# A gated recurrence with two routed expert layers: quadrant inner products, reordered output matmuls, and the first scaling on another engine

### Which function is being tuned?

```python
for t in range(S):                      # B, H, S, D = 4, 8, 768, 40
    kt, vt, rt = (k[:, :, t], v[:, :, t], r[:, :, t])
    wt, at, bt = (w[:, :, t], a[:, :, t], b[:, :, t])
    y[:, :, t] = np.einsum('bhd,bhde->bhe', rt, state)
    Sa = np.einsum('bhde,bhe->bhd', state, at)
    state_decay = state * wt[:, :, None, :] - np.einsum('bhd,bhe->bhde', Sa, bt)
    state = state_decay + np.einsum('bhd,bhe->bhde', vt, kt)
...
logits = x @ w_gate                     # x: 3072 x 320, twice with other weights
expert = argmax(logits)
out = gate * (relu(x @ w1[expert]) @ w2[expert])
```

### What does the change do?

The inner products of even chunks are made by 64 matmuls with 64 rows and 64 columns of weights, in place of 32 with 128 columns. The outputs of a chunk are split: the part from the state stays, the part from M goes behind the solved U when the slot's even chunk is processed. The turn of y goes behind the solved U of the odd chunk. VectorE scales a, b and k of set 0 in place of GpSimd, and GpSimd clears `rvm` and `ZV` in place of VectorE. The router's part of x is copied before the two parts of x itself. `WARM` goes from 11 to 9 for the first layer, `LAST_FILL` from 2 to 1.

```diff
--- before.py
+++ after.py
@@ -65,8 +65,8 @@
 TABLES_IN = 16 * 2
 STEP_EXP, STEP_ONEHOT, STEP_SIG = 2, 6, 8
 AHEAD = 3
-WARM = 11
-SOLVED_FILL, LAST_FILL, FETCH_FILL = 5, 2, 3
+WARM = (9, 11)
+SOLVED_FILL, LAST_FILL, FETCH_FILL = 5, 1, 3
 BLK = 16
 NBLK = C // BLK
 SPLIT = BLK // 2
@@ -600,7 +600,8 @@
             nc.gpsimd.memset(T_T[:, :], 0.0).then_inc(cleared, 1)
             nc.gpsimd.memset(Z_diag, 0.0).then_inc(z_cleared, 1)
             nc.gpsimd.memset(D_nat[:, :], 0.0).then_inc(d_cleared, 1)
-            nc.gpsimd.memset(UV_even, 0.0).then_inc(cleared, 1)
+            for t in (UV_even, rvm[:, :], ZV[:, :]):
+                nc.gpsimd.memset(t, 0.0).then_inc(cleared, 1)
             pool.wait_ge(ag_cleared, 1)
 
             def heads(t):
@@ -654,16 +655,15 @@
                 nat_set, gram_set = j + 1, j + 2
                 nats, grams = live_sets(nat_set, gram_set)
                 if grams:
-                    if gram_set == 0:
-                        scale_first(0)
                     if nats and nat_set:
                         pool.wait_ge(solve_step, SOLVE_STEPS * (nat_set + 1))
                     if gram_set >= 2:
                         pool.wait_ge(r_ready, 2 * gram_set - 3)
-                    scale_a(2 * gram_set + 1)
-                    pool.wait_ge(bk_landed[gram_set % 2], 128 * (gram_set // 2 + 1))
-                    for u in (2 * gram_set, 2 * gram_set + 1):
-                        scale_bk(u)
+                    if gram_set:
+                        scale_a(2 * gram_set + 1)
+                        pool.wait_ge(bk_landed[gram_set % 2], 128 * (gram_set // 2 + 1))
+                        for u in (2 * gram_set, 2 * gram_set + 1):
+                            scale_bk(u)
                 if nats:
                     mask_gk(2 * nat_set)
                 if grams:
@@ -795,14 +795,13 @@
                 act.wait_ge(x_ready, k + 1)
                 if k >= 2:
                     act.wait_ge(x_written[k % 2], 32 * (k // 2))
-                t, s = set_of(k)
-                for b in range(2):
-                    copy(x_stage[:, k % 2, b, :].rearrange("p (a o d) -> p a o d", a=NPAIR, o=2),
-                         pair[2][:, b, :].rearrange("p (a o d) -> p a o d", a=NPAIR, o=2)[:, :, :, 0:D], x_copied)
                 if k >= 2:
                     act.wait_ge(lg_summed, k - 1)
                 copy(lg_parts[:, k % 2],
                      pair[2][:, :, :].rearrange("p b (a t) -> p b a t", t=P)[:, :, :, D:D + 2 * E], x_copied)
+                for b in range(2):
+                    copy(x_stage[:, k % 2, b, :].rearrange("p (a o d) -> p a o d", a=NPAIR, o=2),
+                         pair[2][:, b, :].rearrange("p (a o d) -> p a o d", a=NPAIR, o=2)[:, :, :, 0:D], x_copied)
 
             def write_x(k):
                 act.wait_ge(x_copied, 3 * (k + 1))
@@ -1096,13 +1095,19 @@
                     for a in range(NPAIR):
                         at = (b * NPAIR + a) * C
                         rt = slice(c * C, (c + 1) * C)
-                        for o in range(2):
+                        for role in range(2 * (c == 0)):
+                            for o in range(2):
+                                q = half_rows(o)
+                                last = mm(pair[2][half_rows(o ^ role), o, at:at + C],
+                                          UV_in[k % 2][q, b, a, c, role ^ o, :],
+                                          r_in[k % 2][q, b, a, rt], start=True, stop=True)
+                        for o in range(2 * (c == 1)):
                             q = half_rows(o)
                             last = mm(pair[2][:, o, at:at + C], UV_in[k % 2][q, b, a, c].rearrange("p r t -> p (r t)"),
                                       r_in[k % 2][q, b, a, rt], start=True, stop=True)
                 last.then_inc(m_ready, 1)
 
-            def outputs(u):
+            def outputs_old(u):
                 k, c = divmod(u, CC)
                 pe.wait_ge(nat_copied, u + 1)
                 pe.wait_ge(r_copied, min(u + 2, NU))
@@ -1114,6 +1119,8 @@
                         mm(bank[6][0:SPAN, at:at + C], S_nat[:, u % 2, b, a, 0:SPAN],
                            r_in[k % 2][:, b, a, c * C:(c + 1) * C], start=(a == 0 and b == 0), stop=False,
                            skip_group_check=True)
+
+            def outputs_new(u):
                 pe.wait_ge(m_masked, u + 1)
                 for b in range(2):
                     for a in range(NPAIR):
@@ -1163,24 +1170,28 @@
                         corner(j)
                     if c == 0:
                         if 0 <= u - 1 < NU:
-                            outputs(u - 1)
+                            outputs_old(u - 1)
                         if nats:
                             natural(u + CC)
                     else:
                         if nats:
                             natural(u + CC)
                         if 0 <= u - 1 < NU:
-                            outputs(u - 1)
+                            outputs_old(u - 1)
+                            outputs_new(u - 1)
                         if j == -1:
                             pe.wait_ge(router_in, 32)
                             pe.wait_ge(solve_step, SOLVE_STEPS)
                             fill(SOLVED_FILL)
                         if nats:
                             join_first(j + 1)
-                        if 0 < j <= NK:
-                            turn_y(j - 1)
                     if chain:
                         solved(u)
+                    if c == 0 and 0 <= u - 1 < NU:
+                        outputs_new(u - 1)
+                    if c == 1 and 0 < j <= NK:
+                        turn_y(j - 1)
+                    if chain:
                         if has_next(u):
                             state(u)
                     if u == NU - 1:
@@ -1200,7 +1211,7 @@
                     last = mm(view(n, E, NG), tab(name), onehot[:, :, :].rearrange("p t e -> p e t"),
                               start=True, stop=True)
                 last.then_inc(L["count_ready"][s], 1)
-                fill(WARM)
+                fill(WARM[s])
                 for g in range(NG):
                     if g % (NG // PARTS) == 0:
                         pe.wait_ge(L["place_set"][s], g // (NG // PARTS) + 1)
@@ -1281,8 +1292,6 @@
             dve.wait_ge(ones_set, 3)
 
             def clear_rest():
-                for t in (rvm, ZV):
-                    v.memset(t[:, :], 0.0).then_inc(cleared, 1)
                 v.memset(T_rows[:, :, :, :], 0.0).then_inc(rows_set, 1)
                 dve.wait_ge(tables_in, TABLES_IN)
                 dve.wait_ge(rows_set, 1)
@@ -1305,6 +1314,24 @@
                     dve.wait_ge(y_done, 2 * (k - 4) + 2)
                 v.tensor_tensor_scan(F_run[:, k % 4, :], w_in[:, 0:RUN * (C + 1)], start_at[:, :],
                                      0.0, ALU.mult, ALU.add).then_inc(f_scanned, 1)
+
+            def scale_set_0():
+                dve.wait_ge(f_scanned, 1)
+                dve.wait_ge(ag_cleared, 1)
+                dve.wait_ge(a_landed, 32)
+                for u in range(CC):
+                    for o in range(2):
+                        q = head_rows(o)
+                        v.tensor_tensor(
+                            AG[q, u, o].rearrange("p b a t -> p (b a) t"),
+                            a_in[q, :, :, u * C:(u + 1) * C].rearrange("p b a t -> p (b a) t"),
+                            fruns(0)[q, u::CC, 0:C], ALU.mult).then_inc(a_scaled, 1)
+                dve.wait_ge(bk_landed[0], 128)
+                for u in range(CC):
+                    both = bk_in[0].rearrange("p b a c r t -> p (b a) c r t")[:, :, u]
+                    ends = E_run[:, 0, 2:].rearrange("p (n t) -> p n t", t=C + 1)[:, u::CC, 0:C]
+                    v.tensor_tensor(both, both, ends.unsqueeze(2).to_broadcast([P, 2 * NPAIR, 2, C]), ALU.mult
+                                    ).then_inc(bk_scaled, 1)
 
             def solve_first(k):
                 if k == 0:
@@ -1401,6 +1428,7 @@
                 if loads:
                     decays(j + 3)
                 if j == SLOTS[0]:
+                    scale_set_0()
                     clear_rest()
                 if chain:
                     y_out(2 * j)
```

### What did one profiled run look like?

How to read it: one execution, slowest core, us unless ns; L and a number is a source line. 1 busy time by engine, 2 the same in 40 slices (tenths; PEclk the granted TensorE clock), 3 DMA queues, 4 the chain that set the end, 5 groups by cost and what they waited for, 6 DMA issues and landing times.

```text
span 1189.2 us, 36969 instructions
## 1 busy us (share of the span) xinstructions
PE 1066.2 (90%) x16070; PEld 910.4 (77%) x16070; DVE 572.4 (48%) x864; ACT 421.2 (35%) x575; POOL 329.7 (28%) x279
## 2 busy tenths in 40 slices
PE   2489999899989899889999999997599999988997
PEld 1378888788878898758888888886378888866885
DVE  8555557856557552255677777768611111110111
ACT  0144444554444454314333333331033333323331
POOL 7343445434455310010222222222022222211220
PEclk7678899999999898989999999999799999988999
DMA  5244444454444432340333142331113133333000
GB/s 118 63 108 89 110 88 106 123 121 99 102 89 113 112 64 65 130 134 12 116 122 118 56 129 85 118 114 53 49 34 121 35 120 116 122 116 109 23 12 1
DMA packets 181906, 107.37 MB, mean 90 GB/s; under 512 B 136120, under 2 KB 164800, under 8 KB 181620
## 3 DMA queue, kind: packets, MB, share of 16 engines
q1 hardware_dynamic: 171600, 85.00, 27.5%
q0 software_dynamic: 6016, 16.05, 4.4%
q10 hardware_dynamic: 4132, 3.96, 1.0%
HBM read 87.51 MB, written 22.09 MB: 92 GB/s over the span
## 4 chain that ended last, share of the span: by engine, by line
PE 66%; SPq 16%; DMA 6%; DVE 4%; issue 4%; ACT 2%; POOL 1%; ACTq 0%; POOLq 0%; DVEq 0%
PE pair L1251 22%; PE pair L1232 19%; PE pair L1239 6%; SPq L423 5%; SPq L474 3%; SPq L455 3%; DMA t_dram<-T_rows 2%; PE pair L1219 2%; SPq L436 2%; PE pair L1101 2%; SPq L443 2%; PE bank L1114 2%; PE pair L1050 1%; SPq L483 1%; PE pair L1133 1%
## 5 line engine op out<-in xcount | busy, mean ns | idle before, releaser
L1251 PE MATMUL pair<-abk_own,H_nat 128*128 x992 | 277.8, 433 | 2.0 <-DVE S_nat L1537 1.7
L1232 PEld LDWEIGHTS pair<-H_nat,rvm 128*128 128x128 f32 x1984 | 237.5, 197 | 23.9 <-issue 12.5
L1232 PE MATMUL pair<-H_nat,rvm 128*128 128x128 f32 x1984 | 239.2, 281 | 12.7 <-issue 10.3
L1251 PEld LDWEIGHTS pair<-abk_own,H_nat 128*128 128x128 f32 x992 | 184.0, 190 | 71.8 <-issue 3.2
L722 ACT ACTIVATE rvm<-ring_own 128x2560 f32 x62 | 145.0, 2339 | 102.6 <-issue 80.4
L876 ACT ACTIVATE H_nat<-pair 128x512 f32<-128x512 f32 x62 | 37.0, 597 | 323.6 <-PE pair L1239 323.6
L1537 DVE TENSOR_SCALAR S_nat<-pair,gate_all 128x320 f32<-128x320 f32 x62 | 34.1, 551 | 206.2 <-PE pair L1251 206.2
L1530 DVE TENSOR_SCALAR H_nat<-pair 128x512 f32<-128x512 f32 x62 | 42.5, 686 | 167.3 <-PE pair L1239 152.0
L635 POOL TENSOR_SCALAR_AFFINE_SELECT AG<-AG 64x512 f32<-64x512 f32 x48 | 62.8, 1308 | 142.1 <-ACT AG L722 139.7
L703 POOL DMA_INDIRECT out<-S_nat,token_all x31 | 31.5, 1016 | 246.6 <-DVE S_nat L1537 238.6
L703 POOL DMA_INDIRECT between<-S_nat,token_all x31 | 33.9, 1094 | 233.8 <-DVE S_nat L1548 225.7
(11 more groups left out here) (142 smaller groups left out, 1448.2 us busy)
## 6 DMA issues: line engine op xcount, KB each, us to landing
abk_own<-w SPq DMA_DIRECT2D x16, 1280.0 KB, 8.7
ring_own<-w SPq DMA_DIRECT2D x16, 512.0 KB, 3.6
ring_own<-w SPq DMA_DIRECT2D x32, 256.0 KB, 4.5
t_dram<-T_rows SPq DMA_DIRECT2D x12, 384.0 KB, 3.6
ring_own<-w SPq DMA_DIRECT2D x32, 128.0 KB, 5.1
w_in<-wT SPq DMA_DIRECT2D x48, 80.0 KB
abk_own<-aT SPq DMA_DIRECT2D x24, 160.0 KB
abk_own<-bT SPq DMA_DIRECT2D x48, 80.0 KB
```

The costliest lines, as they stand in the source:

```text
L1232: mm(to, w1_now[:, par, k * F + m * P:k * F + m * P + P], xT[:, (0, 2 - m // 4)[k], :], start=(m % 4 == 0 and k == 0), stop=False, skip_gr ...
L1251: last = mm(bank[5][:, 0:DM], hidT[par][:, k, :], ring2[:, bass.ds(place, 1), k, :].rearrange("p a d -> p (a d)"), start=(k == 0), stop=(k ...
```

### How long did it take before?

| | |
|---|---|
| time, median of 3 runs | 1190.87 us (1189.8 to 1195.37) |
| profiled execution, its time | 1190.92 us |
| span of the profile | 1189.2 us |
| mean granted TensorE clock | 0.947 |
| TensorE matmul busy | 1066.2 us (90%) |
| VectorE busy | 572.4 us (48%) |
| ScalarE busy | 421.2 us (35%) |
| GpSimd busy | 329.7 us (28%) |
| chain that ended last | PE 66%, SyncE's queue (SPq) 16%, DMA 6%, VectorE 4%, issue 4% |

### Faster or slower?

New time over old: 0.9889, so faster.

The changed kernel took 1170.88 us (median of 4 executions, 1169.93 to 1172.51); the kernel before, measured with it, 1190.34 us (median of 4, 1187.24 to 1195.37). The comparison gives a ratio of 0.9889 with a 95% interval of 0.984 to 0.9938: 13 us faster, between 7 and 19. This is less than the 19.5 us between the two medians. The kernel before was measured again with each of the three groups of experiments, on three chips, with medians of 1184.7, 1181.3 and 1183.2 us (single executions from 1172 to 1190). The changed kernel was not, so an experiment set against its 1170.9 us is a comparison between groups.

What follows compares the result with a forecast made beforehand. The prediction took SyncE's full queue to bound the recurrence's middle and TensorE only its end. From 1191 us it took 4 for the last sets, 2 for the start and 2 for the fills: 1183 us, range 1175 to 1190.

Steps and rivals of the forecast that it cites:

- In the middle SyncE's queue is full, so TensorE's savings turn into waiting: Middle of the recurrence: the queue issues the same DMAs before and after, so TensorE's savings there bring nothing.
- The last sets gain 4 us: Last two or three sets, about 400 to 508 us: 1.8 us a set saved on TensorE, 4 us together.
- The start gives 2 us, handed on by the full queue: Start: VectorE's scalings end sooner, so the load of a, those behind it and the send of G come 2 us sooner.
- Two warming fills less and one last fill less give 2 us: Fills on TensorE's chain: two warming fills less up to 2 us, one last fill perhaps half; counted as 2 us together.
- The strongest way to the other side: more waiting costs the clock: Recurrence or experts' start: more waiting or fewer fills lower TensorE's clock, giving 1197 us; chance of slower 0.09.

### Why the forecast had the direction right and the size too small

The forecast was 1183 us with a range of 1175 to 1190. The four executions of the changed kernel have a median of 1170.9, below that range; by the ratio to the kernel before it is 1177, with an interval of 1171 to 1183, so 13 us gained where 8 were forecast. Faster was right, and the place of the main gain too. That the sum came this near is partly luck: one term of 2 us did not come, one of 4 us measured over 10, and 7 us that the profiles show in the middle were not forecast.

The main cause: the turn of y moved behind the solved U. It fills the time in which TensorE waited for ScalarE's copies in the last sets, after which TensorE's clock no longer falls there. With the turn of y alone moved the kernel took 1179.3 us against 1183.2, ratio 0.9941 (0.9898 to 0.9983), with the whole reordering alone the ratio was 0.9888 (0.9827 to 0.995). The changed kernel without the reordering took 1186.5 us, no faster than the kernel before (ratio 1.0025), while the kernels measured with it that kept the reordering and lacked one other part took 1171.3 to 1176.1. That comparison makes the reordering look somewhat larger than it is, since with one last fill less the old order opens a second gap wider, which cost that kernel 5.3 us in its profile. In the profiles the largest gain lies where nothing but TensorE's chain sets the time: in the tail, from the last send of solved rows to the last router logits, 60.05 us before, 53.5 with the turn of y moved, 49.7 after the whole change.

Step by step:

- *In the middle SyncE's queue is full, so TensorE's savings turn into waiting.* Right. Nine times four extra tiny issues, 1.83 us for four and 16.5 in all, made the changed kernel some 14 to 17 us slower (1187.8 us). Between 100 and 430 us the queue waited 0.4 us for TensorE and 28.1 us for its own transfers to land. Quadrant inner products alone took 1188.3 us against 1184.7, ratio 1.0032 (0.9973 to 1.0092); in odd chunks as well, no gain over the even ones. The 10 us that 12 x 0.84 us would be never showed.
- *The last sets gain 4 us.* The place was right and this was the term with the largest error: the tail gained 10.4 us between the profiles. The sum counted work saved and waits covered at TensorE's full clock. It left out that the old order itself brought on the lower clock. In slot 10 of the kernel before TensorE idled 1.39 us for a copy by ScalarE, and the next inner products took 3.61 us in place of 2.00, at a granted clock of 0.80 from 460 to 470 us and 0.69 from 470 to 480. Of five profiled kernels with the old order and this gap open, four show the fall; of the nine with the gap filled none does behind it. The price is 4.5 us: on TensorE alone, from the even inner products of set 10 to the odd ones of set 11, the kernel before took 48.6 us, and 44.1 both with one fill of 1.1 us put into the gap and with the one open gap behind which the clock stayed up. Moving the turn of y there made it 41.5 us, the rest of the reordering 39.7, the whole change 38.5. So the work saved and the waits covered came to 5.6 us where 4 were forecast, and the clock gave 4.5 on top. The quadrant inner products did pay here what they were priced at: 1.7 us alone for two chunks of 0.84, 0.9 us in the changed kernel. In time the fill in the gap does not show (1183.9 us against 1183.2, ratio 0.9971, 0.9926 to 1.0017). The forecast had the very row, the 3.61 us, and read it as a risk of the change when it was a cost of the kernel before that the change removes.
- *The start gives 2 us, handed on by the full queue.* Right at the first send, which came 2.9 us sooner. That it reaches the end is not resolved: undone it took 1175.3 us, 4.5 more than the changed kernel, with overlapping intervals, and alone it gave a ratio of 0.9962 (0.9913 to 1.0012). And it is not certain even there: in two of seven profiles with the moved clears VectorE's copy stalled until GpSimd's memsets were done, and the first send came 2.5 us later than before.
- *Two warming fills less and one last fill less give 2 us.* They did not show. Alone they gave a ratio of 1.0012 (0.9931 to 1.0094), which cannot tell 2 us either way. In the two profiles the routing, where the warming fills stand, became 2.0 us longer (28.4 against 26.5) in place of shorter: the sort behind the fills took 8.29 us, at a granted clock of 0.58 from 500 to 510 us, and 5.32 with 11 fills. This happened in four of six profiles with 9 fills and in none of eight with 11. The step priced a fill as pure cost, and what the shorter warming saves the sort can pay back. The one last fill less gave some 0.3 us in the tail. It cannot go without the reordering: with one last fill and the old order TensorE idled 2.23 us before the last inner products in both profiles there are, and in one of them these took 3.37 us in place of 2.00 and all from there to the last logits 13.8 us in place of 8.5.
- *The strongest way to the other side: more waiting costs the clock.* It happened, but where it costs nothing. Between 100 and 430 us the changed kernel lost 17.1 us to the lower clock (each 5 us stretch times one minus its granted clock) and the kernel before 7.1, yet the last send came 10.2 us sooner, which fits a queue that sets the pace there.

Open: between the first and the last send of solved rows the changed kernel's profile gained 7.3 us, where none was forecast. Over all profiles but that with the extra issues this stretch scatters between 386 and 400 us with no part of the change that explains it: 399.4 with the reordering alone, 389.1 with everything but the reordering, 400.3 with both chunks in quadrants. All seven profiles of the kernel before and its variants lie at 395.6 to 399.4 us, and the changed kernel and four of its variants at 386.4 to 394.6; but the groups ran on different chips, so kernel and chip can't be told apart. The shares of the start and the inner products in the total are known to no better than some 5 us.

The Trainium skill, page "TensorE: Matmul & The Clock Gate", section "What's actually happening", says that the throttled state is the default and that activity releases it. By that rule the trace agrees in its direction: filling a gap with matmuls nobody reads made the rest faster. But what brings on the fall stays open. With the fewer fills alone the same gap stood open and the clock stayed at 1.00 from 460 to 480 us; and in four profiles with the old order a second gap of 1.37 or 1.38 us, before the last inner products, had no fall right behind it: they took 2.00 us.

### What carries over to other kernels?

Before counting what a faster instruction saves, find out which stretches its engine really bounds: here TensorE was 90% busy, and only the last 60 us of the recurrence, where SyncE's queue had nothing more to load, paid for savings on it. In those stretches look at the granted clock first; work that has to be done anyway, moved into a wait of one or two us, can be worth more than its own length: here 2.6 us of waits covered and 4.5 us of clock kept. Measure a gain on one engine between two of its own rows: a milestone on another queue hid 1 us here that the engine's own rows show. And a fill is not pure cost: take one out only after looking at the clock of what runs behind it.

### What did the runs show of the hardware that was not expected?

In two of seven profiles with the moved clears a VectorE copy of 128 x 16 elements lasted 7.4 and 7.8 us while GpSimd ran three memsets one after the other. In the other profiles it lasted 1.0 to 1.4 us, and there too it was not free: GpSimd's memset running beside it ended at 13.91 us and the copy within 0.05 us of that. The Trainium skill, page "SBUF — State Buffer", section "Who interferes with whom", says that copies can enter a mode that shares a port pair with GpSimd, and that whoever issues first holds it for the whole instruction. The trace agrees in that the copy's row ends with a memset of GpSimd in every profile. It adds that the loser may miss its turn between two GpSimd instructions: with the start alone the copy started at 12.63 us, the memsets ended at 13.91, 18.23 and 20.39, and it was done at 20.42. The row of the scan behind it ended with it (7.67 us in place of 2.32). Where the clears stayed on VectorE, in all seven profiles, GpSimd had no further memset behind the one that ended at 13.91 us, and the long copy did not occur; another place for the clears was not tried.
